# Clustered attention with two expert layers: q and k turned raw and side by side, their parts split in the turn bank and placed by transfers, cluster products and mask steps dealt out one by one

## The chip, the cores and the metric

The kernel runs on one core of one Trainium2 chip. A core has five engines that run side by side and wait for each other through semaphores: PE (TensorE, matmuls and transposes; PEld is its weight load), DVE (VectorE), ACT (ScalarE), POOL (GpSimd) and SP (SyncE, which here only issues transfers). Sixteen DMA engines move data between device memory (DRAM) and SBUF and inside SBUF. PE writes its results to PSUM, which here has eight banks of 128 partitions x 512 fp32 columns. The metric is the device time of one execution in microseconds (us); lower is better.

## The reference

There are 2 x 8 heads of 768 queries and keys with 64 features. Each query and key goes to the nearest of its head's 16 centroids, and a query sees only the keys of its own cluster. Two expert layers follow.

```python
c_n = centroids / (norm(centroids) + 1e-06)
q_assign = argmax(einsum('bhsd,hcd->bhsc', q / norm(q), c_n), axis=-1)
k_assign = argmax(einsum('bhsd,hcd->bhsc', k / norm(k), c_n), axis=-1)
mask = q_assign[:, :, :, None] == k_assign[:, :, None, :]
scores = where(mask, scale * matmul(q, k.transpose(0, 1, 3, 2)), -1e9)
attn = exp(scores - max(scores))
out = matmul(attn / (sum(attn) + 1e-09), v)
x = out.transpose(0, 2, 1, 3).reshape(1536, 512)
return moe2(moe(x))          # two layers of 8 experts, one expert per token
```

## The kernel before

**Two parts of each number.** The matmuls take q and k in a shortened fp32 form (fp32r), so each value is split into a high part and a rest, the low part. For head h (buffers h % 3) four tiles of 128 x 768 hold the features as rows and the 768 queries or keys as columns: qA is q's high part over its low part, kA is k's low part over its high part, qB and kB hold the high parts again, 32 rows of masks below them and, in qB only, three rows of the maximum. A score group of one key tile (128 keys, `scores`, L760) is four matmuls: kA with qA (the two mixed products), kB with qB (high times high, masks, maximum), each on two halves of 384 queries.

**What happens to a head, in order.** SP loads q and k raw (`load`, L253), each partition with 6 x 64 numbers in one piece. ACT copies them into the high parts (`hi`, L299 and L300). POOL subtracts and gets the low parts (`lo`, L431). PE turns the 128 x 128 tiles of high and low part side by side (`turn_a`, L689: six of q and six of k, three in a turn bank). ACT copies the four filled banks to qA and kA (`evac_a`, L308). SP copies the high parts on to qB and kB (`double_hi`, L262 and L263). PE multiplies each of the 12 tiles by the head's centroids (`assign`, L706: six of q in a row, six of k in a row; 16 centroids in two parts are 32 columns). DVE makes masks of that in seven steps that follow each other (`masks`, L547 to L553). PE turns the masks (`turn_b`, L718). ACT casts them to qB (L316), DVE to kB (`evac_b`, L560). PE makes 12 half products of 128 x 384 for the maxima (`maxima`, L732), DVE takes the maximum of each (L568), and seven small steps follow (`chain`, L585 to L592), whose three parts PE turns (`turn_m`, L746) and ACT puts into qB (L326). Then come the six score groups, two exponentials of each on ACT (in fp32, L348, and as high part in fp16, L356), the low part as a difference on POOL (`rest`, L441; seven tiles at the end on DVE, L601), the products with v's two parts (`weigh_hi`, L783 and L784, twelve matmuls; `weigh_lo`, L793, six), a plain sum of v (`sum_v`, L773 and L774), and the division on DVE (`out`, L611 to L617) with a last sum on POOL (`add_up`, L454).

**What sets the order.** Each engine runs its own list, written out by hand in its `step(s)` function; steps 2 to 13 are alike. In step s, PE turns and assigns head s + 2, takes maxima of head s + 1, scores of head s and value products of heads s - 1 and s. Two PSUM banks, turn0 and turn1, are used in turn by whatever PE turns (a: features, b: masks, m: maximum) and by the maxima (x). The table `turn_order` fixes who uses them in which order; PE waits in `bank_free` until the bank's last content has been read, for `a` by ACT's copy. ACT and DVE get their waits from the same table.

At the end of its list SP loads the first layer's weights (`at_end`, L1776 and L1779; w1 lies where v lay, and waits until v is split for all heads) and copies x out. Then the expert layers run.

## Time and profile before

| | us |
|---|---|
| median of 3 runs | 674.8 |
| lowest, highest | 674.71, 678.94 |
| span of the profiled execution, first to last instruction | 674.7 |
| attention in it, up to POOL's last sum | 268.4 |
| first and second expert layer in it | the other 406.3 |

The page gives the profiled execution by its span only; the span equals the lowest of the runs to 0.1 us. Busy over the whole span: PE 96%, PEld 79%, DVE 64%, ACT 60%, POOL 44%. These shares mix the attention, where four engines are close to full, with the expert layers, where PE and its weight loads are. Matmuls are pipelined, so their durations overlap: what one costs is read from the start of one to the start of the next.

### The profile page before, as it was taken

To read this page: it belongs to the slowest core of one execution; us is meant where nothing else is said; L and a number is where in the kernel's file an instruction comes from. 1 tells how busy PE (TensorE), PEld (TensorE's weight loads), DVE (VectorE), ACT (ScalarE), POOL (GpSimd) and SP (SyncE) were. 2 spreads that over 40 slices of the span, in tenths; PEclk is the share of its full clock that TensorE was granted. 3 is DMA by queue.
4 is the path that set the end of the run, shared out by engine and by line. 5 is a ranking of instruction groups with operands and counts; after the bars stand their busy time and mean duration, and the time that the engine had idled before them with its cause. 6 is when DMAs were issued, how large, how long until landed. Compare 5 with 4: busy or idle time off the path is not lost.

```text
span 674.7 us, 14649 instructions
## 1 busy us (share of the span) xinstructions
...
## 2 busy tenths in 40 slices
...
DMA packets 46077, 105.89 MB, mean 157 GB/s; under 512 B 5539, under 2 KB 11683, under 8 KB 46016
## 3 DMA queue, kind: packets, MB, share of 16 engines
...
q8 instruction: 39, 0.64, 0.4%
q14 instruction: 22, 0.18, 0.1%
...
## 4 chain that ended last, share of the span: by engine, by line
PE 53%; DVE 3%; DMA 2%; issue 1%; ACT 0%; POOL 0%; ACTq 0%; POOLq 0%; DVEq 0%
PE hT_ps_layer L1529 11%; PE y_ps_layer L1589 4%; PE y_ps_layer L1586 4%; PE hT_ps_layer L1565 4%; PE hT_ps_layer L1572 4%; PE y_ps_layer L1581 4%; PE hT_ps_layer L1566 4%; PE y_ps_layer L1540 3%; PE y_ps_layer L1544 3%; PE y_ps_layer L1547 2%; PE x_turn_layer L1515 2%; PE hT_ps_layer L1466 1%; PE rank_ps_layer L1553 1%; DMA x<-x_mid 1%; PE count_ps_layer L1553 1%
## 5 line engine op out<-in xcount | busy, mean ns | idle before, releaser
L441 POOL TENSOR_TENSOR probs_lo<-probs,probs_hi 128x768 f16<-128x768 f32 x89 | 146.2, 1650 | 33.8 <-ACT probs_hi L356 31.7
L568 DVE TENSOR_REDUCE max_halves<-turn 128x1 f32<-128x384 f32 x180 | 94.7, 553 | 32.0 <-PE turn L732 30.3
L348 ACT ACTIVATE probs<-scores 128x768 f32<-128x768 f32 x96 | 79.9, 832 | 11.3 <-PE scores L760 11.2
L356 ACT ACTIVATE probs_hi<-scores 128x768 f16<-128x768 f32 x96 | 80.2, 836 | 1.2 <-PE pv L784 0.9
L1529 PEld LDWEIGHTS hT_ps_layer<-xT_layer,w 128*128 128x128 f32 x640 | 73.0, 192 | 0.9 <-DVE xT_layer L1358 0.2
L1529 PE MATMUL hT_ps_layer<-xT_layer,w 128*128 128x128 f32 x640 | 73.1, 275 | 0.0
L1175 ACT ACTIVATE w_hi<-w 128x1024 fp32r<-128x1024 f32 x64 | 62.5, 1047 | 15.3 <-issue 13.6
L732 PE MATMUL turn<-kB,qB 96*128 96x384 f32 x180 | 68.6, 402 | 1.9 <-DVE max_halves L568 1.6
...
L1180 ACT ACTIVATE hT_hi_layer<-hT_ps_layer 128x512 fp32r<-128x512 f32 x20 | 11.9, 597 | 82.7 <-PE hT_ps_layer L1529 82.7
L1408 DVE TENSOR_TENSOR xT_lo_layer<-rank_ps_layer,xT_hi_layer 128x512 fp32r<-128x512 f32 x16 | 11.1, 692 | 74.0 <-ACT xT_hi_layer L1196 71.3
L760 PE MATMUL scores<-qA,kA 128*128 128x384 f32 x192 | 54.1, 363 | 2.0 <-ACT probs_hi L356 2.0
...
L1565 PE MATMUL hT_ps_layer<-w_hi,xT_hi_layer 128*128 128x512 f32 x128 | 50.0, 391 | 0.3 <-DVE xT_lo_layer L1372 0.3
L1566 PE MATMUL hT_ps_layer<-w_hi,xT_lo_layer 128*128 128x512 f32 x128 | 50.0, 391 | 0.0
L760 PE MATMUL scores<-qB,kB 99*128 99x384 f32 x192 | 49.8, 341 | 0.0
L783 PE MATMUL pv<-v_hi_and_one,probs_hi 128*128 128x65 f16 x576 | 46.3, 195 | 0.0
L784 PE MATMUL pv<-v_lo,probs_hi 128*128 128x64 f16 x576 | 45.7, 194 | 0.0
L783 PEld LDWEIGHTS pv<-v_hi_and_one,probs_hi 128*128 128x128 f16 x576 | 37.5, 99 | 8.1 <-issue 3.1
L1207 ACT ACTIVATE x<-hT_ps_layer 128x512 f32<-128x512 f32 x16 | 9.4, 586 | 54.4 <-PE hT_ps_layer L1572 54.4
L1254 DVE TENSOR_TENSOR w_lo<-w,w_hi 128x1024 fp32r<-128x1024 f32 x32 | 37.1, 1221 | 5.6 <-ACT w_hi L1192 5.6
L732 PEld LDWEIGHTS turn<-kB,qB 96*128 96x128 f32 x180 | 33.1, 190 | 9.0 <-DVE max_halves L568 3.9
...
## 6 DMA issues: line engine op xcount, KB each, us to landing
...
qk_raw<-in_q_dram SPq DMA_DIRECT2D x16, 192.0 KB, 3.2
qk_raw<-in_k_dram SPq DMA_DIRECT2D x16, 192.0 KB, 3.0
qB<-qA SPq DMA_DIRECT2D x16, 192.0 KB, 2.8
kB<-kA SPq DMA_DIRECT2D x16, 192.0 KB, 3.2
...
```

The lines of the kernel that those rows point to most:

```text
L348: nc.scalar.activation(probs[slot][:].rearrange("p (n c) -> p n c", n=2), sc[kt % 2][:, :, 0:HALF], ACT.Exp, scale=SCALE).then_inc(probs_r ...
L356: nc.scalar.activation(p_hi[slot][:].rearrange("p (n c) -> p n c", n=2), sc[kt % 2][:, :, 0:HALF], ACT.Exp, scale=SCALE).then_inc(probs_re ...
L441: nc.gpsimd.tensor_tensor(p_lo[slot][:], probs[slot][:], p_hi[slot][:], ALU.subtract).then_inc(p_lo_pool, 1)
L568: nc.vector.tensor_reduce(mh[:, u // 2, u % 2:u % 2 + 1], turn[b][:, 0:HALF], AX.X, ALU.max).then_inc(turn_free[b], 1)
L732: nc.tensor.matmul(turn[b][:, 0:HALF], QB[r][0:ROWS_MASK, t * P:(t + 1) * P], KB[r][0:ROWS_MASK, n * HALF:(n + 1) * HALF], start=True, sto ...
L760: m = nc.tensor.matmul(sc[kt % 2][:, n, 0:HALF], lhs[:, kt * P:(kt + 1) * P], rhs[:, n * HALF:(n + 1) * HALF], start=(part == 0), stop=(pa ...
L783: nc.tensor.matmul(pv_o[:, t, :], p, v_hi[r][:, kt, 0:D + 1], start=False, stop=False, skip_group_check=True)
L784: m = nc.tensor.matmul(pv_o[:, t, 0:D], p, v_lo[r][:, kt, :], start=False, stop=(kt == T - 1), skip_group_check=True)
L1175: nc.scalar.activation(W2H[par][:, c, :], W2[par][:, c, :], ACT.Copy).then_inc(w2_hi, 1)
L1529: t = nc.tensor.matmul(hp[n][:, i * P:(i + 1) * P], W1[par][:, c, f * P:(f + 1) * P], xT[:, c, :], start=(c == 0), stop=(c == CD - 1))
L1565: nc.tensor.matmul(hp[n][:], xTH[:, c * P:(c + 1) * P], W1H[:, c, at], start=(c == 0), stop=False)
L1566: nc.tensor.matmul(hp[n][:], xTL[:, c * P:(c + 1) * P], W1H[:, c, at], start=False, stop=False)
```

## The change

- A head's raw tile now holds k and q side by side per token: 6 x (64 of k, 64 of q). PE turns that tile as it lands (`turn_raw`), six transposes of 128 x 128 in two turn banks. No engine splits anything before.
- ACT copies the bank to kq_hi (`hi`, two halves), DVE subtracts kq_hi from the same bank and writes kq_lo (`lo`, two halves). The bank is free when the subtraction is done. POOL has no part in it any more.
- SP places the parts by six transfers of 64 x 768 per head (`place`): the high parts of k and q to kB and qB and to kA and qA, the low parts to kA and qA.
- Cluster products read kq_hi and kq_lo: 12 per head as before, but each with 64 columns (16 centroids, two parts, once for k's rows and once for q's; the other half of the weights is zero), a high and a low one summed for each tile. They are dealt out singly among other matmuls, and so are the mask steps, max steps and division steps on DVE.
- v is split two heads ahead (`split_v(s + 2)`); three low parts of the last head stay on DVE, the other four go to POOL. mh has two buffers; the lists of the start and of the end are written out anew.

```diff
-    raw = [sb(f"qk_raw{i}", [P, 2, T * D], F32) for i in range(NB)]
-    natq = sb("q_features", [P, T, 2 * D], F32R)
-    natk = sb("k_features", [P, T, 2 * D], F32R)
+    raw = [sb(f"kq_raw{i}", [P, T, 2, D], F32) for i in range(NB)]
+    kq_hi = sb("kq_hi", [P, S], F32R)
+    kq_lo = sb("kq_lo", [P, S], F32R)
...
-    CC = sb("centroids_T", [P, HEADS, C, 2], F32R)
+    CC = sb("centroids_T", [P, HEADS, 2, C, 2], F32R)
...
-    mh = sb("max_halves", [P, T, 2], F32)
+    mh = [sb(f"max_halves{i}", [P, T, 2], F32) for i in range(2)]
...
+    step_turns = lambda s: [
+        ("x", s, 6), ("x", s, 7), ("x", s, 8), ("x", s, 9), ("x", s, 10), ("x", s, 11), ("a", s + 2, 0),
+        ("a", s + 2, 1), ("b", s + 1, 0), ("m", s, 0), ("x", s + 1, 0), ("x", s + 1, 1), ("x", s + 1, 2),
+        ("x", s + 1, 3), ("x", s + 1, 4), ("x", s + 1, 5)]
...
     def bank_free(pe, kind, h, n=0):
-        if free_before[kind, h, n]:
+        if held_before[kind, h, n] is None:
+            return
+        held, head, half = held_before[kind, h, n]
+        if held == "a":
+            pe.wait_ge(lo_done, 2 * head + half + 1)
+        elif held == "b":
+            pe.wait_ge(q_masks_in, head + 1)
+            pe.wait_ge(k_masks_in, head + 1)
+        else:
             pe.wait_ge(turn_free[turn_uses[kind, h, n] % 2], free_before[kind, h, n])
...
+    RESTS_BY_DVE = ((15, 1), (15, 3), (15, 5),)
 
     def rest_by_dve(h, kt):
-        return h == HEADS - 1 or (h == HEADS - 2 and kt == T - 1)
+        return (h, kt) in RESTS_BY_DVE
...
                 if h >= NB:
                     sp.wait_ge(lo_done, 2 * (h - NB) + 2)
-                src = (qd[h], kd[h])
+                src = (kd[h], qd[h])
                 for n in range(2):
-                    sp.dma_start(raw[r][:, n, :], src[n]).then_inc(loaded[r], 16)
+                    sp.dma_start(raw[r][:, :, n, :], src[n].rearrange("p (t d) -> p t d", d=D)).then_inc(loaded[r], 16)
+            def place(h):
                 r = h % NB
-                b, _ = use("a", h, 3)
-                sp.wait_ge(turn_free[b], left("a", h, 3))
-                sp.dma_start(QB[r][0:D, :].bitcast(F32), QA[r][0:D, :].bitcast(F32)).then_inc(hi_doubled[r], 16)
-                sp.dma_start(KB[r][0:D, :].bitcast(F32), KA[r][D:2 * D, :].bitcast(F32)).then_inc(hi_doubled[r], 16)
+                if h >= NB:
+                    sp.wait_ge(scored[(T - 1) % 2], (T // 2) * (h - NB) + T // 2)
+                sp.wait_ge(hi_done, 2 * h + 2)
+                sp.dma_start(KB[r][0:D, :].bitcast(F32), kq_hi[0:D, :].bitcast(F32)).then_inc(placed_b[r], 16)
+                sp.dma_start(QB[r][0:D, :].bitcast(F32), kq_hi[D:2 * D, :].bitcast(F32)).then_inc(placed_b[r], 16)
+                sp.dma_start(KA[r][D:2 * D, :].bitcast(F32), kq_hi[0:D, :].bitcast(F32)).then_inc(placed_a[r], 16)
+                sp.dma_start(QA[r][0:D, :].bitcast(F32), kq_hi[D:2 * D, :].bitcast(F32)).then_inc(placed_a[r], 16)
+                sp.wait_ge(lo_done, 2 * h + 2)
+                sp.dma_start(KA[r][0:D, :].bitcast(F32), kq_lo[0:D, :].bitcast(F32)).then_inc(placed_a[r], 16)
+                sp.dma_start(QA[r][D:2 * D, :].bitcast(F32), kq_lo[D:2 * D, :].bitcast(F32)).then_inc(placed_a[r], 16)
...
+            for h in range(HEADS):
+                place(h)
+                if h + NB < HEADS:
...
```

The diff goes on with ACT, DVE and PE (functions first, then the lists of the steps 3 to 12):

```diff
+            def hi(h, *halves):
+                for n in halves:
                     b, m = use("a", h, n)
                     act.wait_ge(turned[b], m + 1)
+                    if h > 0 and n == 0:
+                        act.wait_ge(placed_a[(h - 1) % NB], 64 * ((h - 1) // NB) + 64)
+                        act.wait_ge(placed_b[(h - 1) % NB], 32 * ((h - 1) // NB) + 32)
+                        act.wait_ge(logits_done, h)
+                    nc.scalar.activation(kq_hi[:, n * HALF:(n + 1) * HALF], turn[b][:, 0:HALF], ACT.Copy).then_inc(hi_done, 1)
...
+                exp_full(s - 1, 3)
+                exp_high(s - 1, 3)
+                hi(s + 2, 0)
+                exp_full(s - 1, 4)
+                hi(s + 2, 1)
+                exp_high(s - 1, 4)
+                masks_q(s + 1)
+                evac_m(s)
+                exp_full(s - 1, 5)
+                exp_high(s - 1, 5)
+                exp_full(s, 0)
+                exp_high(s, 0)
                 exp_full(s, 1)
-                evac_a(s + 2, 2, 3)
                 exp_high(s, 1)
+                split_v(s + 2)
                 exp_full(s, 2)
-                hi(s + 3)
                 exp_high(s, 2)
...
-            def lo(h, n):
-                if not live(h):
-                    return
-                nat, at, hi = ((natq, D, 0), (natk, 0, D))[n]
-                pool.wait_ge(hi_done, 2 * h + n + 1)
-                nc.gpsimd.tensor_tensor(nat[:, :, at:at + D], raw[h % NB][:, n, :].rearrange("p (t d) -> p t d", d=D),
-                                        nat[:, :, hi:hi + D].bitcast(F32), ALU.subtract).then_inc(lo_done, 1)
...
+                add_up(s - 2)
+                rest(s - 1, 3)
+                rest(s - 1, 4)
                 rest(s - 1, 5)
                 rest(s, 0)
-                split_v(s)
-                add_up(s - 1)
+                split_v(s + 2)
                 rest(s, 1)
-                lo(s + 3, 0)
                 rest(s, 2)
...
+            def lo(h, *halves):
+
+                for n in halves:
+                    b, _ = use("a", h, n)
+                    dve.wait_ge(hi_done, 2 * h + n + 1)
+                    nc.vector.tensor_tensor(kq_lo[:, n * HALF:(n + 1) * HALF], turn[b][:, 0:HALF],
+                                            kq_hi[:, n * HALF:(n + 1) * HALF].bitcast(F32), ALU.subtract).then_inc(lo_done, 1)
...
+            def masks(h, *steps):
+                for n in steps:
+                    if n == 0:
+                        dve.wait_ge(logits_done, h + 1)
+                        ins = nc.vector.tensor_reduce(lg, pairs, AX.X, ALU.add)
+                    else:
+                        dve.wait_ge(mask_steps, MASK_STEPS * h + min(n, 5))
...
+            def chain(h, *steps):
...
+                chain(s, 1)
+                masks(s + 1, 3)
+                chain(s, 2)
+                masks(s + 1, 4)
+                chain(s, 3)
+                masks(s + 1, 5, 6)
+                chain(s, 4)
+                lo(s + 2, 0)
+                chain(s, 5)
+                lo(s + 2, 1)
+                chain(s, 6)
+                masks_k(s + 1)
+                maximum(s + 1, 0, 1, 2, 3, 4, 5, 6, 7)
+                out(s - 1, 0, 1)
+                maximum(s + 1, 8)
+                out(s - 1, 2)
+                maximum(s + 1, 9)
+                out(s - 1, 3)
+                maximum(s + 1, 10)
+                masks(s + 2, 0)
+                maximum(s + 1, 11)
+                masks(s + 2, 1)
+                chain(s + 1, 0)
+                masks(s + 2, 2)
...
-            def assign(h, of_k):
...
+            def turn_raw(h, *halves):
+                for n in halves:
+                    if n == 0:
+                        pe.wait_ge(loaded[r], 32 * (h // NB) + 32)
+                    b, _ = use("a", h, n)
+                    bank_free(pe, "a", h, n)
+                    for t in range(T // 2):
+                        at = T // 2 * n + t
+                        ins = nc.tensor.transpose(turn[b][0:2 * D, t * P:(t + 1) * P], raw[r][:, at, :, :].rearrange("p n d -> p (n d)"), ident[:])
+                    ins.then_inc(turned[b], 1)
+            def assign(h, *products):
+
+                for n in products:
+                    t, low = n // 2, n % 2
+                    if n == 0:
+                        pe.wait_ge(cen_ready, 8)
+                        wait(pe, mask_steps, MASK_STEPS * h)
+                        wait(pe, max_steps, MAX_STEPS * (h - 1))
+                    if t % (T // 2) == 0:
+                        pe.wait_ge(lo_done if low else hi_done, 2 * h + t // (T // 2) + 1)
+                    m = nc.tensor.matmul(lgp[:, t * 4 * C:(t + 1) * 4 * C], (kq_lo if low else kq_hi)[:, t * P:(t + 1) * P],
+                                         CC[:, h, :, :, :].rearrange("p w c a -> p (w c a)"), start=not low, stop=bool(low))
+                    if n == 2 * T - 1:
+                        m.then_inc(logits_done, 1)
...
+                weigh_lo(s - 2, 3)
+                maxima(s, 6)
+                assign(s + 1, 5)
+                weigh_lo(s - 2, 4)
+                maxima(s, 7)
+                assign(s + 1, 6)
+                weigh_hi(s - 2, 5)
+                weigh_lo(s - 2, 5)
+                maxima(s, 8)
+                scores(s - 1, 2)
+                assign(s + 1, 7)
+                maxima(s, 9, 10)
+                assign(s + 1, 8)
+                scores(s - 1, 3)
+                assign(s + 1, 9, 10)
+                maxima(s, 11)
+                assign(s + 1, 11)
+                sum_v(s - 1)
+                weigh_hi(s - 1, 0)
+                weigh_hi(s - 1, 1)
+                turn_raw(s + 2, 0)
+                scores(s - 1, 4)
+                turn_raw(s + 2, 1)
+                scores(s - 1, 5)
+                weigh_lo(s - 1, 0)
+                weigh_hi(s - 1, 2)
+                turn_b(s + 1)
+                weigh_hi(s - 1, 3)
+                weigh_lo(s - 1, 1)
+                turn_m(s)
+                assign(s + 2, 0)
+                weigh_hi(s - 1, 4)
+                maxima(s + 1, 0)
                 assign(s + 2, 1)
-                maxima(s + 1, 9)
-                scores(s, 3)
-                sum_v(s)
-                maxima(s + 1, 10)
-                weigh_hi(s, 0)
-                scores(s, 4)
-                weigh_hi(s, 1)
-                weigh_hi(s, 2)
-                maxima(s + 1, 11)
-                weigh_lo(s, 0)
-                turn_b(s + 2)
-            run(step)
+                weigh_lo(s - 1, 2)
+                assign(s + 2, 2)
+                maxima(s + 1, 1)
+                assign(s + 2, 3)
+                maxima(s + 1, 2)
+                scores(s, 0)
+                maxima(s + 1, 3, 4)
+                scores(s, 1)
+                maxima(s + 1, 5)
+                assign(s + 2, 4)
```

`order` rows below give an engine's program as it is issued, in the program's names; a count behind x stands for equal rows. The first place is PE's list in a middle step, around the turn of a head's features and its cluster products. Before, the six tiles of k are turned in a row, and its six products are made in a row (centroids_T is the moving operand):

```order
L793 MATMUL pv<-v_hi_and_one,probs_lo 128x65 x6
L689 MATMUL turn<-ident,k_features 128x128 x6
L760 MATMUL scores<-qA,kA 128x384 x2
L760 MATMUL scores<-qB,kB 128x384 x2
L732 MATMUL turn<-kB,qB 128x384 x2
L706 MATMUL cluster_logits_ps<-centroids_T,kA 128x32 x6
L732 MATMUL turn<-kB,qB 128x384
```

Now there are two transposes of three tiles (kq_raw), each followed by a score group:

```order
L901 MATMUL turn<-ident,kq_raw 128x128 x3
L959 MATMUL scores<-qA,kA 128x384 x2
L959 MATMUL scores<-qB,kB 128x384 x2
L901 MATMUL turn<-ident,kq_raw 128x128 x3
L959 MATMUL scores<-qA,kA 128x384 x2
L959 MATMUL scores<-qB,kB 128x384 x2
L986 MATMUL pv<-v_hi_and_one,probs_lo 128x65 x6
```

and the cluster products of 64 columns stand singly between maxima, score groups and value products:

```order
L986 MATMUL pv<-v_hi_and_one,probs_lo 128x65 x6
L937 MATMUL turn<-kB,qB 128x384
L959 MATMUL scores<-qA,kA 128x384 x2
L959 MATMUL scores<-qB,kB 128x384 x2
L914 MATMUL cluster_logits_ps<-centroids_T,kq_lo 128x64
L937 MATMUL turn<-kB,qB 128x384 x2
L914 MATMUL cluster_logits_ps<-centroids_T,kq_hi 128x64
L959 MATMUL scores<-qA,kA 128x384 x2
L959 MATMUL scores<-qB,kB 128x384 x2
L914 MATMUL cluster_logits_ps<-centroids_T,kq_lo 128x64
L914 MATMUL cluster_logits_ps<-centroids_T,kq_hi 128x64
L937 MATMUL turn<-kB,qB 128x384
```

What moved: six of twelve transposes are gone, and no row of products stands together any more; the products of one head are spread over two steps. The second place is DVE's list between one head's logits and the cast of its masks. Before:

```order
L547 TENSOR_REDUCE cluster_logits_ps<-cluster_logits_ps 128x192
L548 TENSOR_REDUCE cluster_top<-cluster_logits_ps 128x12
L549 TENSOR_TENSOR cluster_logits_ps<-cluster_logits_ps,cluster_top 128x192
L550 TENSOR_TENSOR cluster_logits_ps<-cluster_logits_ps,tie_b 128x192
L551 TENSOR_REDUCE cluster_top_order<-cluster_logits_ps 128x12
L552 TENSOR_TENSOR masks<-cluster_logits_ps,cluster_top_order 128x6x16
L553 TENSOR_TENSOR masks<-cluster_logits_ps,cluster_top_order 128x6x16
L568 TENSOR_REDUCE max_halves<-turn 128x1 x3
L560 CAST kB<-turn 32x768
L585 TENSOR_REDUCE cluster_logits_ps<-max_halves 128x6
L586 TENSOR_SCALAR no_key<-cluster_logits_ps 128x6
```

Now:

```order
L651 TENSOR_TENSOR cluster_logits_ps<-cluster_logits_ps,cluster_top 128x192
L688 TENSOR_SCALAR no_key<-cluster_logits_ps 128x6
L653 TENSOR_TENSOR cluster_logits_ps<-cluster_logits_ps,tie_b 128x192
L690 TENSOR_SCALAR cluster_logits_ps<-cluster_logits_ps 128x6
L655 TENSOR_REDUCE cluster_top_order<-cluster_logits_ps 128x12
L692 CAST max_parts<-cluster_logits_ps 128x6
L657 TENSOR_TENSOR masks<-cluster_logits_ps,cluster_top_order 128x6x16
L659 TENSOR_TENSOR masks<-cluster_logits_ps,cluster_top_order 128x6x16
L694 TENSOR_TENSOR cluster_logits_ps<-cluster_logits_ps,max_parts 128x6
L634 TENSOR_TENSOR kq_lo<-turn,kq_hi 128x384
L696 CAST max_parts<-cluster_logits_ps 128x6
L634 TENSOR_TENSOR kq_lo<-turn,kq_hi 128x384
```

What moved: mask steps of the next head (L649 to L659) and max steps of this one (L684 to L698) alternate, and the two subtractions out of the turn bank (L634, kq_lo) stand between the last max steps, ahead of the cast of the masks.

## Rows read from the trace of the kernel before

**Rows 1.** Busy us: start:end length, PE PEld DVE ACT POOL, PEclk, DMA, GB/s.

```profile
60.47:221.80 161.33, 161.33 (x2114) 144.15 (x2114) 132.78 (x342) 151.62 (x243) 148.61 (x111) 1.00 0.19 53
...
104.21:118.87 14.66, 14.66 (x197) 13.10 (x194) 12.07 (x32) 13.78 (x23) 13.50 (x11) 1.00 0.20 57
```

**Rows 2.** Timeline of PE, one step: start, us, line, out<-in, count.

```profile
105.00 0.49 PE L689 MATMUL turn<-ident,q_features 128*128 128x128 f32 x3
105.33 0.19 PE L783 MATMUL pv<-v_hi_and_one,probs_hi 128*128 128x65 f16 x1
...
105.69 0.52 PE L689 MATMUL turn<-ident,q_features 128*128 128x128 f32 x3
...
108.03 0.82 PE L706 MATMUL cluster_logits_ps<-centroids_T,qA 128*128 128x32 f32 x6
108.70 0.60 PE L732 MATMUL turn<-kB,qB 96*128 96x384 f32 x2
109.14 0.52 PE L760 MATMUL scores<-qA,kA 128*128 128x384 f32 x2
...
109.85 0.37 PE L732 MATMUL turn<-kB,qB 96*128 96x384 f32 x1
...
111.96 0.85 PE L689 MATMUL turn<-ident,k_features 128*128 128x128 f32 x6
112.57 0.59 PE L760 MATMUL scores<-qA,kA 128*128 128x384 f32 x2
```

**Rows 3.** Groups of that step by form: busy, mean ns, idle before, releasers.

```profile
L568 DVE TENSOR_REDUCE max_halves<-turn 128x1 f32<-128x384 f32 x13 | 6.9, 553 | 2.3 <-PE turn L732 2.2
...
L732 PEld LDWEIGHTS turn<-kB,qB 96*128 96x128 f32 x12 | 2.2, 190 | 0.3 <-ACT kA L308 0.2
...
L431 POOL TENSOR_TENSOR k_features<-qk_raw,k_features 128x384 fp32r<-128x384 f32 x1 | 1.0, 1007 | 0.0
...
L308 ACT ACTIVATE qA<-turn 128x384 fp32r<-128x384 f32 x2 | 1.0, 490 | 0.3 <-PE turn L689 0.2
```

**Rows 4.** Timeline of DVE in that step.

```profile
104.48 0.95 DVE L560 CAST kB<-turn 32x768 fp32r<-32x768 bf16 x1
...
114.77 0.56 DVE L547 TENSOR_REDUCE cluster_logits_ps<-cluster_logits_ps 128x192 f32<-128x384 f32 x1
115.36 0.36 DVE L548 TENSOR_REDUCE cluster_top<-cluster_logits_ps 128x12 f32<-128x192 f32 x1
...
116.95 0.26 DVE L552 TENSOR_TENSOR masks<-cluster_logits_ps,cluster_top_order 128x96 bf16<-128x96 f32 x1
117.12 0.25 DVE L553 TENSOR_TENSOR masks<-cluster_logits_ps,cluster_top_order 128x96 bf16<-128x96 f32 x1
```

**Rows 5.** Group by form on DVE behind the attention.

```profile
L1260 DVE TENSOR_TENSOR xT_lo_layer<-rank_ps_layer,xT_hi_layer 128x512 fp32r<-128x512 f32 x3 | 2.1, 689 | 0.4 <-ACT xT_hi_layer L1153 0.4
```

**Rows 6.** Single microseconds by stretch: columns as in rows 1.

```profile
5.00:6.00 1.00, 1.00 (x4) 0.40 (x3) 0.83 (x6) 0.00 (x0) 0.00 (x0) 1.00 1.09 392
10.00:11.00 1.00, 1.00 (x9) 0.73 (x8) 0.00 (x0) 1.00 (x3) 0.00 (x0) 1.00 1.14 198
100.00:101.00 1.00, 1.00 (x12) 0.84 (x12) 0.96 (x3) 1.00 (x4) 1.00 (x2) 1.00 0.95 197
```

**Rows 7.** DMA issues of the page: KB each, median us to landing.

```profile
kB<-kA SPq DMA_DIRECT2D x16, 192.0 KB, 3.2
```

**Rows 8.** Timeline of ACT and PE at the start.

```profile
6.56 0.52 ACT L299 ACTIVATE q_features<-qk_raw 128x384 fp32r<-128x384 f32 x1 [2.31 <-DMA qk_raw<-in_k_dram]
...
19.07 0.59 PE L808 MATMUL scores<-kB,qB 96*128 96x384 f32 x2 [0.54 <-DMA kB<-kA]
...
26.77 0.49 PE L746 MATMUL turn<-ident_b,max_parts 128*3 128x128 bf16 x6 [0.22 <-DVE max_parts L592]
```

**Rows 9.** Timeline of PE and POOL at the end of the attention.

```profile
252.97 0.60 PE L760 MATMUL scores<-qA,kA 128*128 128x384 f32 x2
...
267.44 0.99 POOL L454 TENSOR_TENSOR x<-o_attn,o_mean 128x384 f32<-128x384 f32 x1 [6.72 <-DVE o_mean L617]
```

1057 lines of the change are left out of this document (633 added, 424 removed), and 14 rows, old and new, of tables (first_turns, last_turns).

## The prediction

> **What bounds the kernel now.** I read the busy time by stretch first, then one step of the attention in order of time on PE and DVE, then the groups of that step by form, then the start and the end. The stretches are cut at one event of each head, DVE's cast of the k masks into kB: that of head 3 begins at 60.47, that of head 14 at 221.80. The 161.33 us between them are 11 steps of 14.67 us, one per head. In one step (one score group to the same of the next head, 14.66 us) PE has no idle time at all, ACT is busy for 13.78, POOL for 13.50, DVE for 12.07, at a granted clock of 1.00 [rows 1]. So the step is PE's, but ACT and POOL are within 1.2 us of it, and a gain on PE alone would soon be theirs to refuse. Before head 3 lies the start (60.47 us, paced by latencies), behind head 14 the end of the attention (POOL's last sum starts at 267.44 and takes 0.99: 268.43 [rows 9]); from there to 674.7 the two expert layers run, which the change doesn't touch.
>
> **The steady step.** PE's prices are distances from one start to the next, since busy times overlap [rows 2]. Transposes: three in 0.33 (105.00 to 105.33), six in 0.61 (111.96 to 112.57), so 1.27 us for the 12 of a head. The change turns q and k side by side, so six remain: **-0.64**. Cluster products: six in 0.67 (108.03 to 108.70), 0.11 each. There are 12 of them now, with 32 columns each, and 12 afterwards, with 64. Their new price is not in the trace. Lower bound 0.11, if the weights set it; upper bound 0.2, if it goes with the columns. I take 0.11: the transposes [rows 2] also load 128x128 fp32 weights, stream four times the columns, and cost 0.10 to 0.11. That makes **0**, with +1.1 a step (12 x 0.09) as the other end. The Trainium skill ("TensorE: Matmul & The Clock Gate", LDWEIGHTS) says that a weight load takes as long as it has columns, some 107 ns for 128, whatever streams through it; by that the step keeps the 0, by price per column it would grow by 1.1. Third, the product of head h's first key tile now finds its bank held for 0.2 us by ACT's copy of kA [rows 3]; the copies to qA and kA are gone: **-0.2**. Sum: 14.66 - 0.64 - 0.2 = **13.8 us**.
>
> Does another engine refuse it? ACT loses two splits and four copies out of the bank and gains two: four fewer at 0.49, less their overlap some 1.8 us, worth nothing by itself, but it takes ACT to about 12 us. POOL loses both low parts of 1.0 us: 11.5 [rows 3]. Both then have 1.8 us to spare or more. DVE gains both low parts. By the nearest row, the same subtraction out of a bank on 512 columns, 0.69 us [rows 5], I estimate 0.56 for 384, 1.1 for two. In return the seven max steps and the mask steps go in turns. Now each waits for the one ahead: the second mask step starts at 115.36, 0.03 behind the end of the first (114.77 + 0.56); an instruction that waits for nobody starts at 117.12, 0.09 before the end of the one ahead (116.95 + 0.26) [rows 4]. I take 0.1 off each of about 12 steps, -1.2. DVE stays at 12 of 13.8.
>
> Two hand-overs get tight. (1) The transpose's bank is now freed by DVE's subtraction, not by an ACT copy, and the next user of that bank is the turn of the masks. From the last cluster product DVE needs one maximum (0.55 [rows 3]), seven mask steps with max steps between them (0.56, four in 115.36 to 116.95, and two at 0.17, 116.95 to 117.12 [rows 4]: 0.56 + 1.6 + 0.34), one more max step and a subtraction (0.7): 3.7 us. PE meanwhile has sum_v (0.36), two products of the high parts (0.36 each), both transposes (0.66), two score groups (0.71 and more each, 109.14 to 109.85), one high product (0.36, 105.33 to 105.69) and one low, of half as many matmuls (0.18) [rows 2]: 3.8. It fits with 0.1 to spare. (2) The mask turn, then the cast (0.95 [rows 4]) and the first maximum product: DVE and ACT need 1.5 us, PE has 1.7 us of other work. What is late here is late each step, and behind the waiting mask turn stand the rest of head h's value products and all maxima of the next head.
>
> On SP's queue a head has six placements and two loads instead of two and two. A placement took 3.2 us to land [rows 7]; two of them kept the DMA engines at 0.95 for 1 us at 197 GB/s [rows 6]. Six cost about 5 us of the engines' time, loads 1 to 2, in a step of 13.8. The loads queue behind SP's wait for the low parts, but are wanted over a step later; the placed parts are first read about a step after they are issued. So 0.
>
> 11 steps: 11 x (14.67 - 13.8) = **-9.5**.
>
> **The start.** Now ACT's first split begins at 6.56, released by the load of k [rows 8]; PE turns what ACT and POOL have split. The change turns the raw tile as it lands, R. But its rows now land in pieces of 256 bytes, not 1,536, and head 0 shares the engines with v. The DMA engines moved 392 GB/s at 5 to 6 us and 198 at 10 to 11, when the small gate weights were among the packets [rows 6]: 1.18 MB of raw heads take 3.0 or 6.0 us, so R lies between 6.5 and 9.5; I take 7.5. From R: turns and splits 3.1 (including both engines' copies of the centroids), products 1.7, masks 2.6, ACT's two mask casts with a copy and two DMA issues between them 3.6: the first maximum at R + 11.1 = 18.6, against 19.07 now [rows 8]. Then 12 maxima and interleaved steps to the turn of the maxima at R + 21.3 = 28.8; now 26.77 [rows 8], but then seven mask steps of head 1 are still to come, which the change has done. DVE's list from there to head 3's cast is 29 us long, and with 2 us of waits the cast starts at 60: **0**, between -2 and +4.
>
> **The end.** From head 14's cast to the first scores of head 15, by the new order, PE has 25.6 us of work: by the prices above 2.9 for the rest of head 12, 8.4 for head 13, 10.5 for most of head 14, and 3.8 for turns, masks and maxima of head 15 that are not done yet. With 2 us of waits 27.6, then the last head, paced by ACT's twelve exponentials and the closing sums, as now: 268.43 - 252.97 = 15.5 [rows 9]. That makes 43.1 against 46.63 now: **-3.5**. Four of seven low parts on DVE go to POOL, which then has room.
>
> Behind x: the first layer's weights are loaded some 25 us earlier (v's low parts are made two heads ahead), but PE there follows the routing, not the loads: 0.
>
> **Sum:** 674.7 - 9.5 + 0 - 3.5 = **661.7 us**. The profiled execution's 674.7 is also the median of the runs to 0.1.
>
> **Rivals.** (a) *Half of it comes back.* Hand-over (1) has 0.1 us to spare. If each step pays 0.4 more, 14.2, and the end gives only 2: 674.7 - 5.2 - 2 = 667.5. For it: the tight sums; against: DVE has 1.8 us of idle time to catch up in.
>
> (b) *A single product costs its columns.* Then the step is 13.8 + 1.1 = 14.9: +2.5 over 11 steps, the end -2.5: 674.7, no change. The transposes' price speaks against.
>
> (c) *DVE becomes the bound: slower.* The bank is held until DVE has come to it, with chain steps ahead of it in the queue. DVE idles 2.2 us a step behind PE's maxima [rows 3]. If interleaving saves nothing, DVE has 12.07 + 1.2 (two subtractions at 0.6, between my 0.56 and the 0.69 of the wider one) = 13.3; with those 2.2 us of waits left the step is 15.5: 11 x 0.8 = +9, and the end 0: **684**. It decides once more than 1.4 us of DVE's idle time stays (13.3 + 1.4 = 14.7). Against: those waits are for a PE that is late, and shrink as PE gets ahead.
>
> (d) *Late first loads.* R = 9.5 or more, with the same steps: the start +2 to +4, 665. The Trainium skill ("DMA: Bandwidth & Descriptors", Specifications) says that transfers need 512 bytes to run at line rate, against the change's 256; the slower row at 10 to 11 us agrees, though small weights of far under 256 bytes were among those packets. By it the time is this 665.
>
> (e) *Removed work was hidden anyway.* ACT's and POOL's 3.7 us are; PE's 0.65 is not, since PE has no idle time to hide it in. Without any effect: 675.
>
> **Chances.** Forecast (655 to 665) 0.55; (d) 0.08; (a) 0.16; (b) and (e) 0.12; (c) 0.09. Faster by over 1% is below 668.0 (a measurement here can't tell 1% from no change): the forecast, (d) and half of (a), 0.71. Within 1%: the other half of (a), (b) and (e): 0.20. Slower: 0.09. Range: 13.6 a step and an end of -5 give 657, and a start of -2 makes it 655; upwards it takes in (a), (d) and (b) up to 675; (c) and a little below 655 stay out, under 0.2.
>
> **What would show it.** Right: casts of the k masks 13.8 us apart; transposes 6 per head at 0.11; single products 0.11 apart; DVE idle under 2 us a step; first maximum near 18.6; the last 43 us from head 14's cast. Wrong: PE's mask turn waiting for DVE's subtraction in each step by over 0.3; a product that adds 0.2; DVE without idle time; the first turn after 9.5; a granted clock under 1.00 where the start has gaps.

## The result: 0.8% faster, where 1.9% was forecast

| | before | after |
|---|---|---|
| median of 6 runs | 675.36 us | 670.09 us |
| lowest to highest | 674.71 to 678.94 | 668.38 to 673.23 |
| ratio to before, 95% interval | | 0.9916 [0.9889, 0.9943] |
| forecast | | 661.7, range 655 to 675 |

The time lies in the range, and on the side that was forecast, but the gain is 5.3 us of the 13 that were forecast. The profiled execution of after took 671.36 us, 2.06 more than its span of 669.3. The prediction set a span (674.7 and what is taken from it) beside times of runs: span against span it misses by 7.6 us, against the median by 8.4. In before too an execution takes longer than its span (676.23 us for a span of 674.5, in a later measurement), so that the profiled span equals the lowest run is a coincidence of two different measures. From here on spans are compared with spans, medians with medians. The medians of before beside the experiments are 676.12 to 676.77 instead of 675.36, so a difference between medians of two sessions is uncertain by about 1 us, and the ratios to before are the safer figures.

The busy time by stretch, cut at the same events as before (DVE's cast of head 3's and of head 14's k masks, POOL's last sum). Columns as in rows 1:

```profile
0.00:68.88 68.88, 56.13 (x424) 39.41 (x426) 50.37 (x135) 34.71 (x56) 23.07 (x37) 0.90 0.70 156
68.88:218.05 149.17, 148.65 (x2057) 138.91 (x2053) 131.62 (x364) 136.20 (x200) 128.66 (x91) 1.00 0.49 113
218.05:262.17 44.12, 40.79 (x565) 34.54 (x566) 26.94 (x65) 33.92 (x46) 34.61 (x23) 0.96 0.82 290
262.17:669.30 407.13, 390.19 (x2283) 317.10 (x2286) 216.32 (x314) 176.90 (x246) 87.59 (x113) 0.99 0.53 192
```

| stretch | before | forecast | after | change |
|---|---|---|---|---|
| start, to the cast of head 3 | 60.47 | 60.5 | 68.88 | **+8.4** |
| 11 steps | 161.33 | 151.8 | 149.17 | **-12.2** |
| cast of head 14 to the last sum | 46.63 | 43.1 | 44.12 | -2.5 |
| expert layers | 406.27 | 406.3 | 407.13 | +0.9 |
| span | 674.7 | 661.7 | 669.3 | -5.4 |

So the steady step gave more than forecast, and the start took most of it away. The last row is a stretch that the change doesn't touch; it lasted between 405.4 and 407.1 us in the profiles of all the kernels here, so 0.9 there is scatter.

**The steps.** DVE's casts of heads 3, 4 and 14. The first step takes 14.08 us, the last 13.88 (from 204.17 on), the nine between 13.47 each:

```profile
68.88 0.95 DVE L665 CAST kB<-turn 32x768 fp32r<-32x768 bf16 x1
...
82.96 0.95 DVE L665 CAST kB<-turn 32x768 fp32r<-32x768 bf16 x1
...
218.05 0.95 DVE L665 CAST kB<-turn 32x768 fp32r<-32x768 bf16 x1
```

What a step of PE consists of, as distances from one start to the next, summed by line over all PE rows of one step (104.21 to 118.87 before, 109.88 to 123.34 after):

| | before | after | rows of twelve |
|---|---|---|---|
| transposes of features | 1.30 (12) | 0.53 (6) | 0.53 |
| cluster products, 12 | 1.26 | 0.88 | 1.27 |
| maxima, 12 | 2.98 | 2.85 | 3.11 |
| low value products, 36 | 1.13 | 1.31 | 1.50 |
| all else | 7.99 | 7.89 | 7.79 |
| step | 14.66 | 13.46 | 14.20 |

(The last column is an experiment below.) PE's timeline in a step of after shows why the products cost less than forecast:

```profile
111.51 0.20 PE L914 MATMUL cluster_logits_ps<-centroids_T,kq_lo 128*128 128x64 f32 x1
111.55 0.35 PE L986 MATMUL pv<-v_hi_and_one,probs_lo 128*128 128x65 f16 x6
111.73 0.28 PE L914 MATMUL cluster_logits_ps<-centroids_T,kq_hi 128*128 128x64 f32 x1
111.85 0.42 PE L937 MATMUL turn<-kB,qB 96*128 96x384 f32 x1
...
117.69 0.19 PE L914 MATMUL cluster_logits_ps<-centroids_T,kq_hi 128*128 128x64 f32 x1
117.72 0.59 PE L959 MATMUL scores<-qA,kA 128*128 128x384 f32 x2
118.16 0.51 PE L959 MATMUL scores<-qB,kB 99*128 99x384 f32 x2
118.51 0.20 PE L914 MATMUL cluster_logits_ps<-centroids_T,kq_lo 128*128 128x64 f32 x1
118.54 0.27 PE L914 MATMUL cluster_logits_ps<-centroids_T,kq_hi 128*128 128x64 f32 x1
118.65 0.42 PE L937 MATMUL turn<-kB,qB 96*128 96x384 f32 x1
```

Behind a 384-column matmul a product takes 0.03 to 0.04 us until the next start (111.51 to 111.55, 117.69 to 117.72, 118.51 to 118.54); behind a value product 0.12 (111.73 to 111.85), behind another product 0.11 (118.54 to 118.65), as in the rows of six before [rows 2]. Where a value product with its fp16 weights follows, that is the whole price (six of them in 0.18, 111.55 to 111.73, as elsewhere); where a score pair follows, the pair takes 0.44 (117.72 to 118.16) and not 0.35, so that part of the price is handed on. 64 columns instead of 32 cost nothing: 0.11 in a row of either. A product's weight load lasts 0.19 us on PEld; that of the product at 111.51 ran from 111.33 on, while the 384-column matmul of 111.25 was still streaming.

The forecast's -0.2 for the maxima, a wait for ACT's copy of kA, is gone, but in its place their weight loads wait for DVE to read the bank, 0.2 us a step (in this step at 112.11, where it is counted with a product).

**The start.** ACT's timeline: the copies of head 0, and the first of head 1 and of head 2, with ACT's idle time ahead and what ended it:

```profile
8.13 0.87 ACT L318 ACTIVATE kq_hi<-turn 128x384 fp32r<-128x384 f32 x2 [2.16 <-PE turn L901]
...
19.74 0.49 ACT L318 ACTIVATE kq_hi<-turn 128x384 fp32r<-128x384 f32 x1 [9.93 <-DMA qA<-kq_lo]
...
36.24 0.49 ACT L318 ACTIVATE kq_hi<-turn 128x384 fp32r<-128x384 f32 x1 [12.64 <-DMA qA<-kq_lo]
```

SP's queue: the first of the four small gate loads, the first and last placement of head 0 and the last of head 1; then all placements of low parts of q by line, issue and landing:

```profile
7.25 3.00 SPq L2115 DMA_DIRECT2D wg<-in_moe_w_skip_dram  x1
...
12.23 0.54 SPq L265 DMA_DIRECT2D kB<-kq_hi  x1
...
15.47 0.61 SPq L271 DMA_DIRECT2D qA<-kq_lo  x1
...
25.46 0.66 SPq L271 DMA_DIRECT2D qA<-kq_lo  x1
```

```profile
L271 SPq DMA_DIRECT2D qA<-kq_lo x16: 596/605/697, 15.5 to 220.8; - x16
...
DMA to landing us min/median/max: 3.4/4.0/10.7
```

Head 1's tile is turned from 11.62 on, and ACT could copy it at about 12.4, when head 0's products are done. But there is one kq_hi and one kq_lo, and the copy may not overwrite them until the six placements of head 0 have landed: 9.93 us of idle time. Head 2's copy waits 12.64 us for the placements of head 1, the last of which was issued at 25.46 and took 10.7 us to land, against a median of 4.0. PE and DVE stand idle behind the first wait, and the clock falls (first the whole start before, where it did not):

```profile
0.00:60.47 60.47, 54.89 (x453) 38.82 (x458) 47.50 (x120) 37.53 (x62) 29.57 (x44) 1.00 0.42 120
```

```profile
15.00:20.00 5.00, 0.54 (x6) 0.39 (x6) 0.07 (x1) 0.26 (x1) 0.00 (x0) 0.74 1.10 223
...
30.00:35.00 5.00, 4.78 (x14) 2.31 (x16) 3.92 (x17) 0.00 (x0) 0.00 (x0) 0.56 1.13 223
```

PE had done nothing since 15.66, and from 18 the granted clock was 0.50, the lower of its two levels (1.2 GHz). The first maximum and the turn of head 0's maxima answer to rows 8 (19.07 and 26.77):

```profile
23.75 0.78 PE L937 MATMUL turn<-kB,qB 96*128 96x384 f32 x2
...
35.41 0.50 PE L945 MATMUL turn<-ident_b,max_parts 128*3 128x128 bf16 x6
```

### The profile page after: what moved, and what is told of

The parts are those of the page before. It is cut to its first block, busy times and chain, and to the rows that moved or that the text cites. A ratio compares the mean times of both kernels' runs of the same rounds, so it can differ in the third digit from the quotient of the medians.

```text
span 669.3 us, 14432 instructions
## 1 busy us (share of the span) xinstructions
PE 635.8 (95%) x5322; PEld 530.0 (79%) x5330; DVE 425.3 (64%) x877; ACT 381.7 (57%) x546; POOL 273.9 (41%) x261
## 4 chain that ended last, share of the span: by engine, by line
PE 54%; DVE 3%; DMA 2%; issue 1%; ACT 0%; POOL 0%; ACTq 0%; POOLq 0%; DVEq 0%
PE hT_ps_layer L1877 11%; PE y_ps_layer L1937 4%; PE y_ps_layer L1934 4%; PE hT_ps_layer L1913 4%; PE y_ps_layer L1929 4%; PE hT_ps_layer L1920 4%; PE hT_ps_layer L1914 4%; PE y_ps_layer L1888 3%; PE y_ps_layer L1892 3%; PE y_ps_layer L1895 2%; PE x_turn_layer L1863 2%; PE hT_ps_layer L1814 1%; DMA x<-x_mid 1%; PE rank_ps_layer L1901 1%; PE count_ps_layer L1901 1%
## 5 line engine op out<-in xcount | busy, mean ns | idle before, releaser
L501 POOL TENSOR_TENSOR probs_lo<-probs,probs_hi 128x768 f16<-128x768 f32 x93 | 152.6, 1657 | 58.9 <-ACT probs_hi L354 56.4
L671 DVE TENSOR_REDUCE max_halves<-turn 128x1 f32<-128x384 f32 x192 | 102.3, 552 | 26.6 <-PE turn L937 23.5
L348 ACT ACTIVATE probs<-scores 128x768 f32<-128x768 f32 x96 | 77.9, 811 | 10.1 <-PE scores L959 9.2
L354 ACT ACTIVATE probs_hi<-scores 128x768 f16<-128x768 f32 x96 | 78.1, 813 | 4.5 <-PE pv L979 3.3
L937 PE MATMUL turn<-kB,qB 96*128 96x384 f32 x192 | 73.4, 410 | 2.7 <-DVE max_halves L671 1.3
L1756 DVE TENSOR_TENSOR xT_lo_layer<-rank_ps_layer,xT_hi_layer 128x512 fp32r<-128x512 f32 x16 | 11.1, 692 | 73.6 <-ACT xT_hi_layer L1544 71.3
L937 PEld LDWEIGHTS turn<-kB,qB 96*128 96x128 f32 x192 | 36.0, 193 | 12.1 <-DVE max_halves L671 7.2
```

The costliest lines, as they stand in the source:

```text
L348: nc.scalar.activation(probs[slot][:].rearrange("p (n c) -> p n c", n=2), sc[kt % 2][:, :, 0:HALF], ACT.Exp, scale=SCALE).then_inc(probs_r ...
L354: nc.scalar.activation(p_hi[slot][:].rearrange("p (n c) -> p n c", n=2), sc[kt % 2][:, :, 0:HALF], ACT.Exp, scale=SCALE).then_inc(probs_re ...
L501: nc.gpsimd.tensor_tensor(p_lo[slot][:], probs[slot][:], p_hi[slot][:], ALU.subtract).then_inc(p_lo_pool, 1)
L671: nc.vector.tensor_reduce(mh[h % 2][:, u // 2, u % 2:u % 2 + 1], turn[b][:, 0:HALF], AX.X, ALU.max).then_inc(turn_free[b], 1)
L937: nc.tensor.matmul(turn[b][:, 0:HALF], QB[r][0:ROWS_MASK, t * P:(t + 1) * P], KB[r][0:ROWS_MASK, n * HALF:(n + 1) * HALF], start=True, sto ...
```

## Experiments

Theory A: the start is lost to the single pair of buffers, kq_hi and kq_lo, since the next head's copy waits for transfers that read them. Rival B: the transfers are late whatever waits for them (a crowd on the DMA engines, 256-byte pieces). Rival C: the low clock is the loss. For the steps, theory P: a product's price depends on what stands ahead of it; rival Q: it has one price, and the extra gain came from elsewhere.

### Two buffers (e1_two_buffers)

```diff
-    kq_hi = sb("kq_hi", [P, S], F32R)
-    kq_lo = sb("kq_lo", [P, S], F32R)
+    kq_hi = [sb(f"kq_hi{i}", [P, S], F32R) for i in range(2)]
+    kq_lo = [sb(f"kq_lo{i}", [P, S], F32R) for i in range(2)]
...
-                    if h > 0 and n == 0:
-                        act.wait_ge(placed_a[(h - 1) % NB], 64 * ((h - 1) // NB) + 64)
+                    if h > 1 and n == 0:
+                        act.wait_ge(placed_a[(h - 2) % NB], 64 * ((h - 2) // NB) + 64)
...
```

> The changed kernel with two buffers each for kq_hi and kq_lo (head h uses h % 2), so that ACT's copy of a head's bank waits for the placements of the head before last. Theory A (one buffer: the copy of head 1 waits for all six placements of head 0 to land, 9.93 us of idle ACT, that of head 2 for those of head 1, 12.64 us): both waits go to under 1 us, DVE's cast of head 3 comes at about 60 instead of 68.9, the time falls by 8 us to some 662. Theory B (the transfers themselves are late, because placements, raw loads and v crowd the DMA engines, and matmuls wait for them whatever the copy does): PE waits for placed parts instead, the cast of head 3 stays above 66 and the time within 3 us of 670. The step of 13.46 us stays in both.

Measured: median 664.87, ratio to before 0.9826 [0.9800, 0.9851], 5.2 us below after. ACT's copies of head 1 and 2, the turn of the maxima with the blank matmuls ahead of it, DVE's cast of head 3, and the clock:

```profile
12.22 0.49 ACT L318 ACTIVATE kq_hi<-turn 128x384 fp32r<-128x384 f32 x1 [2.39 <-PE turn L901]
...
27.45 0.49 ACT L318 ACTIVATE kq_hi<-turn 128x384 fp32r<-128x384 f32 x1 [9.31 <-PE turn L901]
```

```profile
27.20 3.53 PE L880 MATMUL pv<-blank 128*128 128x512 bf16 x9
30.66 0.50 PE L945 MATMUL turn<-ident_b,max_parts 128*3 128x128 bf16 x6
```

```profile
64.66 0.95 DVE L665 CAST kB<-turn 32x768 fp32r<-32x768 bf16 x1
```

```profile
20.00:25.00 5.00, 4.94 (x15) 3.67 (x15) 4.14 (x8) 0.00 (x0) 0.00 (x0) 0.50 1.08 328
25.00:30.00 5.00, 5.00 (x14) 2.29 (x14) 4.97 (x19) 0.49 (x1) 0.00 (x0) 0.50 1.07 208
```

No copy waits for a transfer any more, and the cast comes 4.22 us earlier. A holds and B falls for this part: the placements still share the engines with v's loads (head 1's last one took 11.6 us to land), and nobody waits for them. But 64.66 isn't 60: half of the loss stays in this trace, and now the clock is 0.50 from 20 to 30 us with PE busy 4.94 and 5.00 of each 5.

### The small loads behind head 3's placements (e2_small_late)

```diff
-            ahead.small_loads(sp)
-            sp.wait_ge(made, ahead.MADE)
...
                 place(h)
                 if h + NB < HEADS:
                     load(h + NB)
+                if h == 3:
+                    ahead.small_loads(sp)
```

> The changed kernel with one edit on SP's queue: the four small gate loads stand behind the placements of head 3 instead of ahead of those of head 0. They are issued from 7.25 to 12.12, while head 0's low parts are ready at 9.75. Theory A1 (part of the start's loss is SP's queue): the placements of head 0 are issued from about 9.8, ACT's copy of head 1 starts at about 17.3 instead of 19.74, the whole start is 2.4 us shorter, 667.7. Theory A2 (head 2's wait is set by the crowd of the v loads, whatever happened before): head 2's copy still starts at about 36, and the time stays at 670.

Measured: median 670.94 (after: 670.09), ratio 0.9921 [0.9887, 0.9955]. Head 0's placements are issued from 8.98 instead of 12.23, head 1's copy starts at 18.42 instead of 19.74, the cast of head 3 comes at 67.43, 1.45 earlier. The runs lie between 667.06 and 672.45, so that a gain of 1.4 us can't be told in the time: inconclusive there, and in the trace half of what A1 expected. A2's time of 670 fits, but not its start of head 2's copy, which comes at 34.80 and not near 36. Landing ate the other half of A1's gain: the last placement, issued at 12.88, took 5.5 us instead of 4.3 (15.47 to 19.74).

### v's loads early (e4_v_early)

```diff
             load_v(1)
+            load_v(2)
+            load_v(3)
...
             hi(1, 1)
-            load_v(2)
-            load_v(3)
             masks_k(0)
```

> The changed kernel with one edit on ACT's list: the third and fourth load of v are issued right behind the second, at about 5 us, instead of at 21.8 us, where they run into the placements of head 1. Theory A (head 1's last placement, issued at 25.46 and landed at 36.24, waits for v on the DMA engines): it lands about 4 us after its issue, ACT's copy of head 2 starts at about 30 instead of 36.24, the time falls by 4 to 6 us, less what the crowd costs head 0's loads and placements (1 to 2). Theory B (placements are slow by themselves, 256-byte pieces of the raw loads beside them): head 2's copy stays near 36, the time within 2 us of 670.

Measured: median 675.84, ratio 0.9992 [0.9976, 1.0008], 5.7 us slower than after instead of 4 to 6 faster. The last placement of head 1 now lands 4.0 us after its issue (at 29.50) instead of 10.7, and head 2's copy waits for PE and no longer for it, as A said: v's loads were what held it. But that copy comes at 37.15, not at 30, because the crowd has moved to head 1's raw load and head 0's placements, which are issued from 16.52 instead of 12.23:

```profile
14.68 0.90 PE L901 MATMUL turn<-ident,kq_raw 128*128 128x128 f32 x3 [2.90 <-DMA kq_raw<-in_q_dram]
```

```profile
23.80 0.49 ACT L320 ACTIVATE kq_hi<-turn 128x384 fp32r<-128x384 f32 x1 [13.99 <-DMA qA<-kq_lo]
```

The turn of head 1 waits 2.90 us for its load (11.62 in after), the copy of head 1 13.99 us instead of 9.93; the cast of head 3 is at 75.16. My expectation put "1 to 2" on this crowd; against its 4 to 6 of gain the miss is some 10. So the place of v's loads was no slip that could be undone by itself: with one buffer, both places cost.

### Products in rows of twelve (e5_rows)

```diff
                 maxima(s, 6)
-                assign(s + 1, 5)
                 weigh_lo(s - 2, 4)
                 maxima(s, 7)
-                assign(s + 1, 6)
...
                 maxima(s, 11)
-                assign(s + 1, 11)
+                assign(s + 1, *range(12))
```

> The changed kernel with the cluster products of a head in one row of twelve in steps 3 to 13, where the last of them stood. Theory P (a product dealt out singly costs less than its weight load, as the load runs under the 384-column matmul ahead of it: 0.07 us instead of 0.11 from start to start): the step grows from 13.46 to 13.9, the time by 11 x 0.4 = 4 to 5 us. Theory Q (a product has one price wherever it stands, and the step's extra gain came from other waits): the step stays within 0.1 of 13.46, the time within 1.5 us of 670.

Measured: median 678.87, ratio 1.0038 [1.0023, 1.0053]: 8.8 us slower than after, slower than the kernel before. The step is 14.20:

```profile
97.99 0.95 DVE L665 CAST kB<-turn 32x768 fp32r<-32x768 bf16 x1
...
112.19 0.95 DVE L665 CAST kB<-turn 32x768 fp32r<-32x768 bf16 x1
```

```profile
106.71 0.28 PE L914 MATMUL cluster_logits_ps<-centroids_T,kq_hi 128*128 128x64 f32 x1
106.82 0.28 PE L914 MATMUL cluster_logits_ps<-centroids_T,kq_lo 128*128 128x64 f32 x1
```

The step is 0.74 us longer, 11 x 0.74 = 8.1 us. P holds for its own part: products in a row are 0.11 apart (106.71 to 106.82), +0.39 a step by the table above, as P expected (0.4), of which all else gives 0.1 back. The other +0.45 is in the maxima (+0.26) and the low value products (+0.19), and P had no term for it. The weight loads of the maxima in the step of after, and here, show where it comes from:

```profile
L937 PEld LDWEIGHTS turn<-kB,qB 96*128 96x128 f32 x12 | 2.2, 189 | 0.4 <-DVE max_halves L671 0.2
```

```profile
L937 PEld LDWEIGHTS turn<-kB,qB 96*128 96x128 f32 x12 | 2.2, 187 | 0.9 <-DVE max_halves L671 0.5
```

They stand idle 0.9 us ahead of their work instead of 0.4, 0.5 of it until DVE has read the bank. In the list of after a product stands at such a place, between a maximum and the next. So the 0.74 is about half the products' own price and half the loss of a filler; no run separates the two.

### The clock held (e6_clock) and one buffer with the clock held (e9_clock_one)

Blank matmuls where PE stood idle (`warm(n)` makes n of them, 512 columns each). In e6_clock they stand beside the edit of e1_two_buffers:

```diff
-            warm(4)
+            warm(10)
             maxima(0, 0, 1)
             assign(1, 3, 4)
+            warm(1)
             maxima(0, 2, 3)
...
+            warm(3)
             turn_v()
...
             assign(2, 9)
+            pe.wait_ge(v_topped, QUARTERS + 3)
+            warm(4)
             maxima(1, 3, 4)
```

> Two buffers, and beside them matmuls on blank data where PE stood idle between 16 and 41 us (ten instead of four ahead of the first maxima, one more between pairs of maxima of head 0, a few around the turn of v's maximum). With two buffers alone the granted clock fell to 0.50 from 20 to 30 us and again from 40.5 to 47. Theory C (the rest of the start's loss is the clock: maxima at half speed make DVE wait 0.15 to 0.3 us each, nine blank matmuls ahead of the turn of the maxima take 3.46 us instead of 1.9): the clock stays at 1.00, the turn of head 0's maxima comes at 28.9 instead of 30.66, the cast of head 3 at 61 to 62 instead of 64.66, the time at 661.5. Theory D (DVE paces the start, PE's clock is hidden): the cast stays at 64 to 65, the time within 1 us of 665.

> The changed kernel with its single buffer, and the blank matmuls of the run that holds the clock, twenty more while PE waits for head 1's copy (15.7 to 20.4 us). Theory A (the two waits for placements are the first cause): ACT still waits for head 0's placements until about 19.7 and for head 1's until 34 to 36; the cast of head 3 at 66 to 69, the time within 2.5 us of 670. Theory C alone (the low clock is the whole loss): the cast at 62 to 63 and the time at 663 to 664.

The second one has one buffer and `warm(20)` ahead of head 1's first product besides. Measured: two buffers and the clock held 662.30, ratio 0.9791 [0.9768, 0.9813]; one buffer and the clock held 670.94, ratio 0.9927 [0.9901, 0.9954]. First the clock, the turn of the maxima and the cast with two buffers, then the clock and the two copies with one:

```profile
20.00:25.00 5.00, 4.74 (x21) 3.04 (x22) 4.77 (x10) 0.00 (x0) 0.00 (x0) 1.00 1.06 318
25.00:30.00 5.00, 4.09 (x30) 2.21 (x28) 4.96 (x17) 1.78 (x3) 0.00 (x0) 1.00 1.07 231
```

```profile
25.77 2.11 PE L880 MATMUL pv<-blank 128*128 128x512 bf16 x9
28.15 0.49 PE L945 MATMUL turn<-ident_b,max_parts 128*3 128x128 bf16 x6 [0.27 <-DVE max_parts L698]
```

```profile
60.63 0.95 DVE L665 CAST kB<-turn 32x768 fp32r<-32x768 bf16 x1
```

```profile
15.00:20.00 5.00, 4.85 (x26) 2.23 (x26) 0.00 (x0) 0.12 (x1) 0.00 (x0) 1.00 1.09 216
```

```profile
19.88 0.49 ACT L318 ACTIVATE kq_hi<-turn 128x384 fp32r<-128x384 f32 x1 [10.19 <-DMA qA<-kq_lo]
...
35.08 0.49 ACT L318 ACTIVATE kq_hi<-turn 128x384 fp32r<-128x384 f32 x1 [11.69 <-DMA qA<-kq_lo]
```

The four kernels by the cast of head 3, with the medians behind:

| | clock as it falls | clock held |
|---|---|---|
| one buffer | 68.88 (670.09) | 68.24 (670.94) |
| two buffers | 64.66 (664.87) | 60.63 (662.30) |

In these traces the buffer is worth 4.2 us alone; the clock 0.6 with one buffer, where PE waits for ACT anyway, and 4.0 with two. By the medians the buffer is worth 5.2, and the clock 2.6 with two buffers and nothing with one: the profiled execution of e1_two_buffers was the slowest of its four (666.66 us). So 4.0 is what the clock cost in that execution, and some 2.6 in the middle one. C alone falls: at a clock of 1.00 up to 35 us the copies wait about as long as in after, until 19.88 and 35.08 (the clock then fell to 0.50 from 38 to 40, so it was not held everywhere). With two buffers C holds and D falls. Together the two give 8.25, nearly the whole loss of the start: 60.63 against 60.47 before.

### Fewer blank matmuls ahead of the turn (e7_short), and everything together (e8_best)

```diff
-            warm(9)
+            warm(2)
             turn_m(0)
```

> Two buffers, and two instead of nine blank matmuls ahead of the turn of head 0's maxima, the clock left as it falls. With two buffers alone DVE has the last part of the maxima at 28.81, and PE turns them at 30.66, when the nine blank matmuls are through. Theory W (those matmuls stand on the path): the turn comes at 29.0, everything behind 1.7 us earlier, the time at 663.2. Theory D: DVE's two maxima of v, 1.74 us each, are what head 1's maxima wait for, and they wait for nothing of PE; the gain is under 0.7.

> Two buffers, the blank matmuls of the run that holds the clock, two instead of nine ahead of the turn of head 0's maxima, and the small gate loads behind the placements of head 3. If the three parts add up: the cast of head 3 at 60 to 61, where the kernel before has 60.47, and the time at 660 to 661. If they are one and the same loss (a turn that comes when DVE is ready anyway): as the run with the clock held, 661 to 663.

Measured: e7_short 664.25, ratio 0.9809 [0.9777, 0.9840]; e8_best 662.45, ratio 0.9793 [0.9757, 0.9829]. In e7_short head 0's load came later (first maximum at 19.60, with two buffers alone 18.28), so that the cast at 63.87 has to be read from there: 44.27 us instead of 46.38. The turn follows DVE's last part by 0.15 us instead of 1.85, as W said. The 2.1 us are not all W's, since the clock also fell less (0.75 and 0.57 from 20 to 30 us, not 0.50); the medians differ by 0.6 only, which is within D's 0.7, so the two theories stay undecided. In e8_best, with the cast at 61.44, the gains don't add: with the clock held nine blank matmuls end before DVE is ready (25.77 + 2.11, and a wait of 0.27 in e6_clock), and without seven of them PE stood idle for 1.79 and the clock was 0.66 from 30 to 35 us.

### The split of v behind an exponential (e10_split_late)

The end fell 1 us short of its forecast. PE's and ACT's timelines of after at its first long gap, and the clock behind it:

```profile
228.41 0.62 PE L959 MATMUL scores<-qA,kA 128*128 128x384 f32 x2 [1.55 <-ACT probs_hi L354]
```

```profile
225.85 0.62 ACT L341 ACTIVATE v_hi_and_one<-w,v_scale_bits 128x384 f16<-128x384 f32 x1 [2.66 <-PE pv L979]
```

```profile
230.00:234.00 4.00, 4.00 (x66) 3.69 (x65) 1.73 (x8) 3.14 (x5) 3.65 (x5) 0.70 1.06 400
```

```diff
             exp_high(13, 0)
-            split_v(15)
             exp_full(13, 1)
             exp_high(13, 1)
+            split_v(15)
```

> The kernel with two buffers and the clock held, and one more edit at the end of ACT's list: the split of v for head 15 stands behind the exponentials of head 13's second tile instead of ahead of them. Where it stood, ACT idled 2.66 us for head 12's last products, PE then 1.55 us for the exponentials, and the granted clock fell to 0.50 for some 4 us. Theory E (this wait and the clock behind it are why the end gave 2.5 us and not 3.5): from head 14's cast to the end of the attention 42.5 to 43 us instead of 44.2, clock 1.00 there, the time 661 against 662.3. Theory F (the last heads are paced by the exponentials, and what is lost there is caught up): 44.2 stays, the time within 0.5 us of 662.3.

Measured: median 660.88, ratio 0.9762 [0.9743, 0.9781]. The clock behind the place where the gap was, and POOL's last sum:

```profile
220.00:225.00 5.00, 4.58 (x73) 3.69 (x74) 2.80 (x11) 4.84 (x8) 4.82 (x4) 1.00 1.03 391
```

```profile
250.64 0.99 POOL L510 TENSOR_TENSOR x<-o_attn,o_mean 128x384 f32<-128x384 f32 x1 [2.91 <-DVE o_mean L728]
```

From head 14's cast (209.27) to the end of the attention (251.63) it is 42.36 us instead of 44.12 in after and 44.28 in e6_clock: E holds. How much of that is the wait and how much the clock, earlier runs tell. In e2_small_late, e4_v_early and e5_rows ACT waits the same 2.64 to 2.67 us at this place, but the clock stayed at 1.00 (e2_small_late, at the same distance from head 14's cast):

```profile
228.50:232.50 4.00, 3.69 (x65) 3.03 (x66) 1.93 (x9) 3.93 (x6) 4.00 (x5) 1.00 1.06 400
```

The ends of these three took 43.31, 43.30 and 43.19 us; in after and the five experiments in which the clock fell there they took 44.1 to 44.3. So the fall, which the same instructions met in some executions and not in others, cost about 0.9 us, and the wait itself about as much again. This kernel, the change with two buffers, blank matmuls and one line moved, is the fastest of all: 9.2 us below after by the medians, 2.4% below before.

## Why the prediction was wrong, point by point

- **The start is the step that failed**: forecast "0, between -2 and +4", measured +8.4. Its first part was right: R was forecast at 7.5 and the first turn began at 7.61. The sum of the start goes from one split to the first maximum without any term for the placements; their only price is the sentence on SP's queue, "the placed parts are first read about a step after they are issued. So 0". It asked who reads the targets of the placements, and not who writes their sources next: ACT's copy of the next head, which waited 9.93 and 12.64 us. In a steady step the placements have landed some 4 us after their issue, and the next copy comes a whole step later; in the start the copies of heads 0 and 1 follow each other in 4 us where nothing holds them (8.15 and 12.22 in e1_two_buffers). The second buffer takes back 4.2 of the 8.4. With two buffers and the clock held the start runs as it was forecast: first turn 7.50, first maximum 18.50 (forecast 18.6), turn of the maxima 28.15 (28.8), cast 60.63 (60); in after the last three are 23.75, 35.41 and 68.88.
- **The clock in the start** was named under what would make the prediction wrong, and given no price. It is the other half, 4.0 us in the trace and 2.6 in the medians once the copies don't wait (e6_clock). The kernel before has blank matmuls between its first maxima (`warm` in `first_maxima`); its clock is 1.00 over the whole start. They had gone from the new list, and I had not counted what they hold up.
- **The steady step**: forecast 13.8, measured 13.47. The direction and the transposes were right (-0.77 for -0.64); the maxima gave -0.13 for -0.2, and the low value products +0.18, for which there was no term. The products were put at 0, between 0 and +1.1, and gave -0.38. The 0.11 of the rows decided rightly against a price by columns; what I had left out is that a load can run under the matmul ahead of it. The Trainium skill ("TensorE: Matmul & The Clock Gate", Back-to-back issue gap) says that the spacing is set by load and matmul together in a pipeline; the trace agrees, with 0.04 between a 384-column matmul and a value product, and 0.11 in a row.
- **DVE and the hand-overs**: DVE is busy 131.62 of the 149.17 us, 11.97 a step, forecast 12. PE shows no wait for the turn of the masks in the steady steps. Rivals (a) and (c) fall.
- **Rivals (b), (d), (e)**: (b) falls with 0.03 and 0.11; (e) with the step. (d), late first loads, didn't happen: the load was in time. The rate was lower, as (d) has it (265 GB/s at 5 to 6 us, 392 before [rows 6]; no run shows that the smaller pieces are why), and that cost head 0 nothing. The sums of (a), 667.5, and (d), 665, lie nearer to the measured time than the forecast, for reasons that didn't occur. That the time lies in the stated range is luck too: the range was drawn up to 675 for (a), (d) and (b).
- **The end**: forecast -3.5, measured -2.5; the forecast's 2 us of waits had room for the wait of ACT ahead of the exponentials (where the clock stayed at 1.00 behind it, the end gave -3.3 to -3.4), but not for the fall of the clock to 0.70. Without the wait it is -4.3.
- **Small slips in the sums**: the four terms from R to the first maximum add up to 11.0 and not 11.1, and the low end of the range to 655.9. Nothing rests on either.

With these mended, the spans of e10_split_late read 60.29, 148.98, 42.36 and 406.97 against the forecast's 60.5, 151.8, 43.1 and 406.3.
